# Two loads of x handled in halves, and a table issued from another engine's queue

**Profiler page.** One profiled execution on the slowest core, in us unless ns is written; L12 is line 12 of the kernel. 1 busy time (PEld: TensorE's weight loads), 2 busy tenths in 40 slices (PEclk: granted clock), 3 DMA queues, 4 the chain that ended last, 5 costly groups with the idle time before them and its releaser, 6 DMA issues.

```text
span 1140.7 us, 16262 instructions
## 1 busy us (share of the span) xinstructions
PE 1133.3 (99%) x5350; PEld 960.2 (84%) x5350; DVE 808.0 (71%) x1120; ACT 874.9 (77%) x1457; POOL 787.3 (69%) x644
## 2 busy tenths in 40 slices
PE   8999999999999999999999999999999999999998
PEld 8888899888888888888888888888888888888898
DVE  6787756878888888888888887755555556555544
ACT  4777767778888888888889988767667677676665
POOL 0677677877868758768668999857557558557554
PEclk9999999999999999999999999999999999999999
DMA  9476465010020020020021220100100200200100
GB/s 346 120 218 193 147 202 204 15 36 21 1 74 1 1 74 1 1 74 1 6 88 56 73 76 1 38 37 1 62 14 1 75 1 1 70 1 1 38 1 32
DMA packets 44685, 68.47 MB, mean 60 GB/s; under 512 B 3497, under 2 KB 26761, under 8 KB 44602
## 3 DMA queue, kind: packets, MB, share of 16 engines
q1 hardware_dynamic: 44602, 67.43, 17.7%
HBM read 43.04 MB, written 24.48 MB: 59 GB/s over the span
## 4 chain that ended last, share of the span: by engine, by line
PE 99%; DMA 1%; DVE 0%; SPq 0%; issue 0%
PE banks L762 42%; PE banks L740 36%; PE banks L698 3%; PE banks L718 3%; PE banks L669 2%; PE banks L612 2%; PE banks L613 2%; PE banks L617 2%; PE banks L575 2%; PE banks L636 1%; PE banks L633 1%; DMA xb<-in_x 1%; PE banks L639 0%; PE banks L651 0%; PE banks L652 0%; PE banks L654 0%
## 5 line engine op out<-in xcount | busy, mean ns | idle before, releaser
L1620 POOL TENSOR_TENSOR gb_lo<-gb,gbh 128x512 fp32r<-128x512 f32 (+1 forms) x352 | 467.1, 1338 | 262.3 <-ACT gbh L1118 259.6
L1118 ACT ACTIVATE gbh<-gb 128x512 fp32r<-128x512 f32 (+1 forms) x352 | 218.7, 621 | 72.1 <-DVE gb L1358 59.0
L762 PE MATMUL banks<-gb_lo,w1h 128*128 128x512 f32 (+1 forms) x704 | 272.4, 387 | 0.0
L762 PE MATMUL banks<-gbh,w1h 128*128 128x512 f32 (+1 forms) x704 | 272.4, 387 | 0.0
L762 PE MATMUL banks<-gbh,w_lo 128*128 128x512 f32 (+1 forms) x704 | 272.4, 387 | 0.0
L1358 DVE SCALAR_TENSOR_TENSOR gb<-gb,banks 128x512 f32<-128x512 f32 (+1 forms) x144 | 97.0, 673 | 134.6 <-ACT gb L1111 134.6
L762 PEld LDWEIGHTS banks<-gbh,w_lo 128*128 128x128 f32 x704 | 132.2, 188 | 26.0
L762 PEld LDWEIGHTS banks<-gb_lo,w1h 128*128 128x128 f32 x704 | 132.2, 188 | 25.9
L762 PEld LDWEIGHTS banks<-gbh,w1h 128*128 128x128 f32 x704 | 132.2, 188 | 25.7
L1105 ACT ACTIVATE gb<-gb,half_pi 128x512 f32<-128x512 f32 x160 | 115.1, 720 | 33.8 <-DVE gb L1345 33.1
L740 PE MATMUL banks<-th,sh 128*128 128x512 f32 (+1 forms) x352 | 136.5, 388 | 0.0
(11 more groups left out here) (133 smaller groups left out, 2149.3 us busy)
## 6 DMA issues: line engine op xcount, KB each, us to landing
t<-x_spill SPq DMA_DIRECT2D x20, 512.0 KB, 4.8
w<-in_w_ff SPq DMA_DIRECT2D x32, 256.0 KB, 3.8
v<-y_spill SPq DMA_DIRECT2D x24, 260.0 KB
xb<-in_x SPq DMA_DIRECT2D x12, 512.0 KB, 10.7
dbs<-in_db SPq DMA_DIRECT2D x24, 256.0 KB, 2.7
y_spill<-y SPq DMA_DIRECT2D x24, 256.0 KB, 2.3
x_spill<-yt SPq DMA_DIRECT2D x10, 512.0 KB, 3.3
out_y<-yt SPq DMA_DIRECT2D x10, 512.0 KB, 3.1
```

Of the source, the lines that this page charges most:

```text
L762: mm = pe.matmul(bank[:, y_bank(tile) + c, 0:w], wt[:, at:at + P], a[:, 0:w], start=(p == 0 and e == 0 and n == 0), stop=(p == PAIRS - 1 a ...
L1118: act.activation(gbh[n % RING_H][:, 0:w], gb[n % RING_G][:, 0:w], ACT.Copy).then_inc(b_gh, 1)
L1620: pool.tensor_tensor(gbl[n % RING_G][:, 0:w], gb[n % RING_G][:, 0:w], gbh[n % RING_H][:, 0:w].bitcast(fp32), ALU.subtract).then_inc(b_gl, 1)
```

**Starting point.**

| what | value |
|---|---|
| time, median of 3 runs | 1142.34 us (1141.92 to 1142.43) |
| the profiled execution | 1142.67 us, span 1140.7 us |
| TensorE busy | 1133.3 us, 99% of the span |
| VectorE, ScalarE, GpSimd busy | 808.0, 874.9, 787.3 us |
| share of the chain that ended last | TensorE 99%, DMA 1% |
| first transform (line 575) on that chain | 2% |

**Computes.**

```python
def _attn_ref(x, w_r, w_i, b_r, b_i):
    X = np.fft.rfft(x, axis=1)
    Yr = X.real @ w_r - X.imag @ w_i + b_r
    Yi = X.real @ w_i + X.imag @ w_r + b_i
    Yr = np.sign(Yr) * np.maximum(np.abs(Yr) - 0.01, 0.0)
    Yi = np.sign(Yi) * np.maximum(np.abs(Yi) - 0.01, 0.0)
    return np.fft.irfft(Yr + 1j * Yi, n=x.shape[1], axis=1)

def reference(x, w_r, w_i, b_r, b_i, moe_w_in, moe_w_out, moe2_w_in, moe2_w_out):
    x = _attn_ref(x, w_r, w_i, b_r, b_i).reshape(6016, 256)
    h = x @ moe_w_in
    x = (h * np.cos(h)) @ moe_w_out
    h = x @ moe2_w_in
    return (h * np.clip(h + 3.0, 0.0, 6.0) / 6.0) @ moe2_w_out
```

**Change tried.** Block 1 of x, like block 0, is loaded in two transfers (one per batch), folded in two halves and multiplied in two halves. The load of the table `c1s` is issued by ScalarE, ahead of its first instruction, in place of SyncE. The counts that TensorE waits for follow from this.

```diff
+HALVED = 2
-        x_first = [sem(f"x_first{b}") for b in range(BATCH)]
-        x_in = [sem(f"x_in{i}") for i in range(1, XBLOCKS)]
+        x_half = [[sem(f"x_half{i}{b}") for b in range(BATCH)] for i in range(HALVED)]
+        x_in = {i: sem(f"x_in{i}") for i in range(HALVED, XBLOCKS)}
         @block.sync
-            sp.dma_start(c1s[:, :], c1).then_inc(c1_in, 16)
-            for b in range(BATCH):
-                sp.dma_start(xb[0][:, b, :, :], x[0, :, b, :, :]).then_inc(x_first[b], 16)
-            for i in range(1, XBLOCKS - 3):
+            for i in range(HALVED):
+                for b in range(BATCH):
+                    sp.dma_start(xb[i][:, b, :, :], x[i, :, b, :, :]).then_inc(x_half[i][b], 16)
+            for i in range(HALVED, XBLOCKS - 3):
                 load_x(i)
         @block.tensor
-            for b in range(BATCH):
-                for odds in range(2):
-                    pe.wait_ge(folded, 2 * b + odds + 1)
-                    for j in range(b * DC, (b + 1) * DC):
-                        dft1(0, j, odds)
-            for i in range(1, XBLOCKS - 1):
+            for i in range(HALVED):
+                for b in range(BATCH):
+                    for odds in range(2):
+                        pe.wait_ge(folded, 2 * (BATCH * i + b) + odds + 1)
+                        for j in range(b * DC, (b + 1) * DC):
+                            mm = dft1(i, j, odds)
+                            if odds == 1 and i % 2 == 1:
+                                mm.then_inc(dft1_done, 1)
+            for i in range(HALVED, XBLOCKS - 1):
                 ...
-                    pe.wait_ge(folded, 2 * (BATCH - 1) + 2 * i + odds + 1)
+                    pe.wait_ge(folded, 2 * HALVED * (BATCH - 1) + 2 * i + odds + 1)
         @block.scalar
+            act.dma_start(c1s[:, :], c1).then_inc(c1_in, 16)
         @block.vector
-            for b in range(BATCH):
-                dve.wait_ge(x_first[b], 16)
-                fold(0, slice(b, b + 1))
-            for i in range(1, XBLOCKS):
-                dve.wait_ge(x_in[i - 1], 16)
+            for i in range(HALVED):
+                for b in range(BATCH):
+                    dve.wait_ge(x_half[i][b], 16)
+                    fold(i, slice(b, b + 1))
+            for i in range(HALVED, XBLOCKS):
+                dve.wait_ge(x_in[i], 16)
```

More of the change, by code:

```diff
@@ L415, in _ @@
         def _(sp):
-            sp.dma_start(c1s[:, :], c1).then_inc(c1_in, 16)
             def load_x(i):
-                sp.dma_start(xb[i][:, :, :, :], x[i, :, :, :, :]).then_inc(x_in[i - 1], 16)
-            for b in range(BATCH):
-                sp.dma_start(xb[0][:, b, :, :], x[0, :, b, :, :]).then_inc(x_first[b], 16)
-            for i in range(1, XBLOCKS - 3):
+                sp.dma_start(xb[i][:, :, :, :], x[i, :, :, :, :]).then_inc(x_in[i], 16)
+            for i in range(HALVED):
+                for b in range(BATCH):
+                    sp.dma_start(xb[i][:, b, :, :], x[i, :, b, :, :]).then_inc(x_half[i][b], 16)
+            for i in range(HALVED, XBLOCKS - 3):
                 load_x(i)
@@ L593, in _ @@
             pe.wait_ge(u_act, BC * (NG - 2))
-            pe.wait_ge(folded, 2 * (BATCH - 1) + 2 * XBLOCKS)
+            pe.wait_ge(folded, 2 * HALVED * (BATCH - 1) + 2 * XBLOCKS)
             for j in range(BC):
```

**Predicted.** The prediction took x's arrival to bound the kernel's start: block 2's matmuls, from 11.35 us, could follow its fold at 10.4 us, a gain of 0.95 us, taken as 0.9. Predicted 1141.4 us, range 1139.9 to 1142.7 us.

**Effect.** Run time stayed within half a per cent, down by 0.18%.

The changed kernel takes 1140.53 us (median of 20 runs, 1139.85 to 1141.48) against 1142.22 us for the kernel before, timed beside it: 1.7 us or 0.15% less by the medians. The ratio of the two is 0.9982 with a 95% interval of 0.9975 to 0.9988, which is 2.1 us (1.4 to 2.9). It is a little larger than the medians' gap because 4 of the 20 runs of before took 1144.5 us, 2.3 us over its median, and none of the changed kernel did.

A forecast was written before the change was run, and what follows sets the result against it.

The forecast's parts named there:

- TensorE bound, and x at the start: At the kernel's start, bound by x's arrival: only pulling TensorE's 21.68 us piece forward moves the end; TensorE at 99% of span.
- the long piece on TensorE: The first transform, run on TensorE as one piece of 21.68 us, fed from 9.54 us on.
- Block 2 would be the next limit: At the start: halving block 1 does not bring block 2, so the full 2.61 us of idle is not gained.
- the 2.61 us of idle time: TensorE idle before the long piece, as block 1 landed only at 8.77 us; ceiling of the gain with perhaps 0.4 us.
- The estimate of when block 2 had landed before: Landings trail DMA's bytes by 0.9 MB, so block 2 lands at 10.1 us before and 9.7 us after the change.
- The term that was too small: Loads of x issued 0.39 us sooner; block 2's first fold ends at 10.4 us against matmuls at 11.35: 0.95 us gained.
- The forecast's way to a loss: At the start, half-size transfers and a second queue delay block 2 by over 1.3 us; the kernel ends at 1142.9 us.
- The range and the chances: Whole kernel: 1139.9 to 1142.7 us; faster by over 0.2% 0.10, within 0.2% 0.83, slower by over 0.2% 0.07.

**Why the forecast held, and which of its terms was too small.**

**The cause.** The kernel gained because x reached TensorE sooner: the matmuls of block 2 (the third block of x) began sooner, and all that follows is of fixed length. In the two traces of the kernel before they began at 11.42 and 9.98 us, and the first transform ended at 31.22 and 29.87 us. With the whole change they began at 9.07 and 9.62 us, and it ended at 28.96 and 29.52 us. With the table's move alone it ended at 28.44 us in one trace and at 30.07 in another. In all fourteen traces, of eleven kernels, the span is that end plus 1109.2 to 1109.6 us: nothing was won or lost behind the first transform. Either part of the change gives most of it. The table off the head of x's queue gained 1.6 and 1.1 us alone, as DMA ran faster at the start; the halves alone gained 1.35 us, as TensorE was done with block 1 before block 2 was folded. With both, and the table put back behind the first load of x, 0.9 us were gained. The intervals of these gains overlap, so which part counts more is not shown.

**TensorE bound, and x at the start.** The forecast read that only an earlier start of the long piece on TensorE moves the end, with at most about 3 us to be had. That held in every trace. Busy time stayed at 1133.1 to 1134.3 us, with the most where TensorE's passes ran at half pace in the first microseconds.

**Block 2 would be the next limit.** The forecast said that halving block 1 doesn't bring block 2, so not all of the 2.61 us of idle time goes. That was right: in the first trace after the change TensorE waits for block 2, with 0.50 us idle ahead of it, and in the second it starts 0.05 us behind block 2's fold. The estimate of when block 2 had landed before, 10.1 us from the bytes moved, is what that trace gives too (issued at 2.58 us, 7.5 us under way).

**The term that was too small.** The forecast had every load of x issued 0.39 us sooner, block 2 landed and folded 0.39 us sooner for it, and a gain of 0.95 us, of which 0.9 was taken. The gain was 1.7 us by the medians and 2.1 us (1.4 to 2.9) by the ratio. The step fails in its own terms. Block 2 was issued at 2.59 us with the change and at 2.58 us without, since block 1's second load takes the slot that the table left. Nor does the moment of issue set the landing: issued at 4.04 instead of 2.59 us, block 2 still landed at 8.3 us. Two things were missing.

The first is the price of a small load at the head of x's own queue, which the forecast put at its issue alone. Moving the table away gained 1.6 and 1.1 us in two sets of runs, loading it twice cost 1.0 us by the ratio (0 to 2.1), and a load of only 128 bytes in its place took back 0.6 to 0.9 us. Those are 1.5 to 4 times the 0.39 us, though the intervals of the ratios reach down to 0.9 and 0.5 us for the move. What goes with it in the traces is the pace of DMA: 235 to 299 GB/s from 3 to 5 us in six traces with a small load ahead of x or between its first two loads, 325 to 412 GB/s in eight with none. By 8 us the six had moved 1.82 MB on average, and six of the eight (without the two that issue blocks of x late or from a second queue) 2.08 MB. At the 400 GB/s of the next stretch those 0.26 MB are 0.65 us, an estimate of what the pace is worth. How the price divides between slot and bytes, and why DMA is slower, isn't settled.

The second is the sample. The forecast worked from one trace, and that was a late one. Traced again, the unchanged kernel had block 1 at 7.0 instead of 8.77 us and moved 371 instead of 299 GB/s between 6 and 8 us. TensorE's idle time ahead of block 1 was 2.61 us in one and 1.19 us in the other, and of the 2.4 us between the first traces of before and after a part is chance. That the measured time came so near the forecast is in part luck: the size of the gain was forecast at about half, from a landing that moved for another reason.

**What the halves are worth.** Halving alone, with the table in its old place, gained 1.35 us by the medians. On top of the moved table it gained 0.1 and 0.7 us by the medians of two sets, and the intervals of the ratios (0.9978 and 0.9982 with halves, 0.9983 and 0.9987 without) overlap. The mechanism is seen in a trace: with block 1 whole and landed at 7.6 us, block 2's fold was done at 9.55 us and its matmuls came at 10.28 us, because TensorE had got block 1 too late. In another execution of the same kernel block 1 landed at 5.9 us, TensorE had no idle time, and there was nothing to save. The two parts of the change overlap: 1.35 and about 1.3 us alone, 1.7 us together.

**The other side.** The forecast's way to a loss, a second queue and smaller transfers that delay block 2 by over 1.3 us, did not come about with 120 KB on that queue. It is real with more: with four 512 KB blocks on ScalarE's queue, block 2 landed at 12.8 us and the kernel took 1147.4 us. The traced execution of it, its fastest, took 1144.9 us. The other five took 1146.5 us or more, at a granted clock of 0.997 or 0.998 in the mean of the execution against its 1.000; none of those was traced.

**The range and the chances.** 1140.53 us lies in the range, in its lower half, and 0.15% by the medians is within 0.2%; by the ratio 0.18% with an interval up to 0.25% it lies close to that border.

**What stays open.** 25 of 109 runs of the kernel before lay above 1144 us, about 2 us off the rest, and so did 6 of 11 with the table loaded twice. None did of 31 with the whole change, nor of 90 with only the table moved, only block 1 halved, or another variant of the two that kept x's loads on one queue. So a part of the gain is that these executions went away, and that part stands in the ratio and hardly in the medians. Of the 21 of the kernel before whose granted clock is on record, 13 show 0.997 to 0.999 in the mean of the execution; every run of any kernel below 1143 us shows 1.000. The other 8, and the 6 with the table twice, show 1.000 as well, so the clock is not the whole of it. No execution of that kind was traced.

**What to carry to other kernels.**

At the start of a kernel whose TensorE is 99% busy, look for the first input that it waits for, then for the one behind it: the gain of an earlier first block ends where the second lands. Keep everything that isn't needed first off the head of the queue that carries the critical input, but don't put bulk on a second queue beside it: 120 KB moved there gained over 1 us, 2 MB cost 5 us against the kernel before and 7 against the whole change. A small load costs more than its bytes there: 128 bytes took back over half a microsecond, by runs whose intervals overlap. And where a gain of 1 us hangs on when a transfer lands, take two traces of the unchanged kernel first; here they differed by 1.8 us in one landing.

**What the runs showed of the hardware.**

- Landings of the same transfers in the same program vary: block 1 at 7.0 and 8.77 us in the kernel before, at 5.9 and 7.6 us with the table moved. From 8 to 10 us all four traces move 399 to 412 GB/s; the variation lies ahead of that.
- In every trace with a small load (120 KB or 128 bytes) issued from SyncE ahead of x or between its first two loads, DMA moved less from 3 to 5 us: 235 to 299 GB/s in six traces, 325 to 412 in eight without. One more issue on SyncE delayed the next by 0.46 us.
- Issuing a transfer 1.45 us later did not land it later (8.3 us in both, block 2 of x behind two loads of 256 KB); the transfer behind it came 1 us later (10.6 against 9.6 us).
- TensorE's passes of one shape ran at half their later pace in the first microseconds of some executions, until about 7.2 us in the second trace of the whole change (0.85 us for four against 0.45 us) and not at all behind 4.8 us in the first, though the granted clock reads 1.00 in both stretches. TensorE had been at work on the matmuls on zeros since 1.2 us in both. The Trainium skill, page "TensorE: Matmul & The Clock Gate", section "Part 1: The HAM clock gate (the "warmup" mystery)", has the array start at half of its full clock and rise with work; the doubled times agree with that, the column of the granted clock doesn't show it. Block 2 landed at 8.9 us there, so the slow start cost little: its matmuls began 0.05 us behind the fold.
